# Attention: a pair's sums turned by one matmul, their reciprocals spread by a DMA through DRAM

**Trace summary.** How to read it: one execution, slowest core, us unless ns; L and a number is a source line. 1 busy time by engine, 2 the same in 40 slices (tenths; PEclk the granted TensorE clock), 3 DMA queues, 4 the chain that set the end, 5 groups by cost and what they waited for, 6 DMA issues and landing times.

```text
span 872.6 us, 15504 instructions
## 1 busy us (share of the span) xinstructions
PE 824.7 (95%) x5424; PEld 752.9 (86%) x5424; DVE 405.0 (46%) x721; ACT 270.0 (31%) x691; POOL 292.6 (34%) x217
## 2 busy tenths in 40 slices
PE   3898888988799999999999969999999999999998
PEld 2777767877698989898898869999999999999998
DVE  6877778676665554545456372122221302122120
ACT  2666566665532323232311312220110202011010
POOL 5766777665453333444346591000000000000000
PEclk9999999999999999999999989999999999999999
DMA  9464465542020000000003400000000000000000
GB/s 213 111 154 111 122 165 136 127 118 61 15 83 1 0 0 0 0 0 0 0 0 115 174 0 1 0 1 1 36 0 36 0 0 36 0 36 0 36 0 36
DMA packets 27427, 42.03 MB, mean 48 GB/s; under 512 B 3216, under 2 KB 14224, under 8 KB 27408
## 3 DMA queue, kind: packets, MB, share of 16 engines
q1 hardware_dynamic: 27408, 41.79, 17.5%
HBM read 37.06 MB, written 4.72 MB: 48 GB/s over the span
## 4 chain that ended last, share of the span: by engine, by line
PE 83%; DVE 7%; issue 4%; DMA 2%; ACT 2%; SPq 1%; DVEq 0%; POOL 0%; ACTq 0%
PE PS L331 68%; PE PS L412 4%; PE PS L351 3%; PE PS L374 3%; PE PS L386 2%; DMA KR<-in_kT 2%; DVE QS L579 2%; PE PS L519 2%; DVE NMAX L584 2%; DVE XSH L770 1%; ACT PR L858 1%; SPq L256 1%; ACT PT_LAST L875 1%; DVE XSL L772 0%; ACT PT_ODD L875 0%
## 5 line engine op out<-in xcount | busy, mean ns | idle before, releaser
L971 ACT ACTIVATE HH<-PS 128x384 fp32r<-128x384 f32 x72 | 35.4, 492 | 239.1 <-PE PS L331 239.1
L331 PE MATMUL PS<-UH,C_HI 128*128 128x384 f32 x288 | 96.3, 334 | 0.0
L331 PE MATMUL PS<-UL,C_HI 128*128 128x384 f32 x288 | 96.3, 334 | 0.0
L331 PE MATMUL PS<-HH,C_LO 128*128 128x384 f32 x288 | 96.3, 334 | 0.0
L331 PE MATMUL PS<-HH,C_HI 128*128 128x384 f32 x288 | 96.3, 334 | 0.0
L331 PE MATMUL PS<-UH,C_LO 128*128 128x384 f32 x288 | 96.3, 334 | 0.0
L331 PE MATMUL PS<-HL,C_HI 128*128 128x384 f32 x288 | 96.2, 334 | 0.0
L823 DVE SCALAR_TENSOR_TENSOR HL<-PS,HH 128x384 fp32r<-128x384 f32 x72 | 40.1, 557 | 120.1 <-ACT HH L971 120.1
L351 PE MATMUL PS<-KH,QS 128*128 128x128 f32 (+1 forms) x192 | 72.7, 385 | 15.0 <-DVE IDR L697 14.9
L584 DVE TENSOR_REDUCE NMAX<-PS 128x1 f32<-128x128 f32 (+2 forms) x144 | 69.8, 512 | 34.2 <-PE PS L351 22.2
L858 ACT ACTIVATE PR<-PS,NMAX 128x128 f32<-128x128 f32 (+3 forms) x128 | 69.2, 541 | 27.0 <-DVE NMAX L584 24.3
(11 more groups left out here) (117 smaller groups left out, 1957.6 us busy)
## 6 DMA issues: line engine op xcount, KB each, us to landing
QR<-in_qT SPq DMA_DIRECT2D x32, 288.0 KB, 4.3
KR<-in_kT SPq DMA_DIRECT2D x32, 288.0 KB, 5.4
C_RAW<-in_w_c SPq DMA_DIRECT2D x2, 3072.0 KB, 11.0
VB<-in_v SPq DMA_DIRECT2D x16, 256.0 KB, 2.7
out<-XU SPq DMA_DIRECT2D x5, 768.0 KB, 3.3
WKR_RAW<-in_w_kr SPq DMA_DIRECT2D x8, 384.0 KB, 5.8
WV_RAW<-in_w_v SPq DMA_DIRECT2D x8, 256.0 KB, 5.9
T_RAW<-in_w_t SPq DMA_DIRECT2D x8, 128.0 KB, 2.3
```

The costliest lines, as they stand in the source:

```text
L331: last = nc.tensor.matmul(o, a, b, start=start and i == 0, stop=stop and i == n - 1)
L971: nc.scalar.activation(HH[:, f, :], PS[:, f % 3, 0:TILE], ACT.Relu).then_inc(h_hi, 1)
```

**Starting point.**

| | us |
|---|---|
| median of 3 runs | 872.59 (871.1 to 873.31) |
| the profiled execution, timed | 874.47 |
| its span | 872.6 |
| TensorE busy | 824.7 (95%) |
| VectorE busy | 405.0 (46%) |
| ScalarE busy | 270.0 (31%) |
| GpSimd busy | 292.6 (34%) |
| attention, 35 to 240 us: TensorE busy | 183.63 of 205 |
| attention: granted clock | 0.98 |
| attention: share of the DMA engines | 0.43 |

**Computes.**

```python
# q, k, v: 4 x 8 heads x 576 x 64, float32
scores = scale * np.matmul(q, k.transpose(0, 1, 3, 2))
mask = block_i >= block_j                      # blocks of 64 positions
scores = np.where(mask, scores, -1000000000.0)
scores = scores - np.max(scores, axis=-1, keepdims=True)
attn = np.exp(scores)
attn = attn / (np.sum(attn, axis=-1, keepdims=True) + 1e-09)
attn_out = np.matmul(attn, v)
# channel mix: xk, xr are x mixed with x one position before
k = np.maximum(xk @ w_k, 0.0)
x = 1.0 / (1.0 + np.exp(-(xr @ w_r))) * (k * k @ w_v)
# token mix and feed-forward
h = np.maximum(x.T @ w_tok1, 0.0) @ w_tok2
u = x + h.T
out = u + np.maximum(u @ w_ch1, 0.0) @ w_ch2
```

**Modification.** The spread matmuls and the two copies are gone. In the even head of a pair TensorE turns the nine columns of sums with one matmul into nine partitions of PSUM bank 6; VectorE adds 1e-9 and takes the reciprocal there; the load queue writes the reciprocals to a scratch in DRAM (three DMAs), and reads them back with two DMAs, each of which repeats a head's 576 numbers on 64 partitions. The multiplications read that tile. The front multiplication moves from the end of the odd head into the next even head. In the load queue, the first load of values goes out ahead of the loop, and the order inside the loop is changed.

```diff
@@ -142,14 +142,13 @@
         OMU = at("OMU", o + 1440, [2, CD])
         NMAX = at("NMAX", o + 1472, [10])
         SUM = at("SUM", o + 1536, [2, 10])
-        SUMG = at("SUMG", o + 1632, [2, 10])
-        RINV = at("RINV", o + 1728, [2, 10])
-        EIGHTH = at("EIGHTH", o + 1824, [1])
-
-
-        RF = [at("RF", P3 + 29184, [2 * HT]), at("RF_LAST", TOK + 10240, [2 * HT])]
-        RBK = at("RBK", o + 1856, [HT])
-        assert o + 1856 + 4 * HT <= 212800
+        EIGHTH = at("EIGHTH", o + 1632, [1])
+        SUMG = at("SUMG", o + 1664, [P])
+        RINV = at("RINV", o + 2176, [P])
+        assert o + 2688 <= 212800
+
+
+        SPREAD = [at("SPREAD", R + 11264, [S]), at("SPREAD_LAST", TOK + 10240, [S])]
         POFF = [0, 128, 384, 768]
 
         PS = ctx.enter_context(nc.psum_tensor("PS", [P, 8, 512], F32))
@@ -164,7 +163,9 @@
         q_scaled, qk_hi, qk_lo = sem("q_scaled"), sem("qk_hi"), sem("qk_lo")
         s_ready, max_done, exp_done = sem("s_ready"), sem("max_done"), sem("exp_done")
         guard_done, rinv_done = sem("guard_done"), sem("rinv_done")
-        spread_ready, spread_kept = sem("spread_ready"), sem("spread_kept")
+        sums_turned, sums_kept = sem("sums_turned"), sem("sums_kept")
+        inverse_out, spread_in = sem("inverse_out"), sem("spread_in")
+        inverse = nc.dram_tensor("inverse", (2, 2, S), F32, kind="Internal").ap()
         t_ready, pt_ready, pv_done = sem("t_ready"), sem("pt_ready"), sem("pv_done")
         x_front_done, x_back_done = sem("x_front_done"), sem("x_back_done")
         wb_hi, wb_lo = sem("wb_hi"), sem("wb_lo")
@@ -268,6 +268,22 @@
                 sp.wait_ge(pv_done, pair * 2 - 2 + PV_FREE)
                 sp.dma_start(VB[:, s, 0:4, :], v[pair, 0:4 * P, :].rearrange("(j p) d -> p j d", p=P)).then_inc(v_in[s], 16)
                 sp.dma_start(VB[0:HALF, s, 4, :], v[pair, 4 * P:S, :]).then_inc(v_in[s], 16)
+
+            def inverses(it, s):
+
+
+                pair = it * 2 + s
+                sp.wait_ge(rinv_done, pair + 1)
+                for h in range(2):
+                    sp.dma_start(inverse[s, h, 0:4 * P].rearrange("(i q) -> i q", q=P),
+                                 RINV[4 * h:4 * h + 4, :]).then_inc(inverse_out, 16)
+                sp.dma_start(inverse[s:s + 1, :, 4 * P:S], RINV[8:9, :].rearrange("p (h q) -> p h q", h=2)).then_inc(inverse_out, 16)
+                sp.wait_ge(inverse_out, pair * 48 + 48)
+                sp.wait_ge(x_front_done, pair * 3 + XF_FREE)
+                sp.wait_ge(x_back_done, pair + XB_FREE)
+                for h in range(2):
+                    sp.dma_start(SPREAD[final(it, s)][DH * h:DH * h + DH, :],
+                                 inverse[s, h:h + 1, :].to_broadcast([DH, S])).then_inc(spread_in, 16)
 
             def weights(it):
 
@@ -281,14 +297,19 @@
             sp.dma_start(MU[:, 0, :], mu_k.rearrange("(c p) -> p c", p=P), allow_slow_non_contiguous=True).then_inc(mu_in, 16)
             sp.dma_start(MU[:, 1, :], mu_r.rearrange("(c p) -> p c", p=P), allow_slow_non_contiguous=True).then_inc(mu_in, 16)
             weights(0)
+            values(0, 0)
             with sp.Fori(1, PAIRS // 2) as it:
-                for s in range(2):
-                    values(it - 1, s)
-                    next_keys_queries(it, s)
+                values(it - 1, 1)
+                next_keys_queries(it, 0)
+                inverses(it - 1, 0)
+                values(it, 0)
+                next_keys_queries(it, 1)
                 sp.wait_ge(wb_in, it * 32)
                 weights(it)
+                inverses(it - 1, 1)
+            values(PAIRS // 2 - 1, 1)
             for s in range(2):
-                values(PAIRS // 2 - 1, s)
+                inverses(PAIRS // 2 - 1, s)
 
 
             sp.wait_ge(tok_zero, 2)
@@ -360,10 +381,7 @@
                 n = turn_count(it, head, i)
                 pe.wait_ge(exp_done, count(it, head, min(i, 4)) + 1 + E_FREE)
 
-                if head % 2 == 0 and i < 2:
-                    pe.wait_ge(spread_kept, (it * 2 + head // 2) * 2 - 1 + i + SK_FREE)
-                else:
-                    pe.wait_ge(pt_ready, n - 1 + PT_FREE)
+                pe.wait_ge(pt_ready, n - 1 + PT_FREE)
                 if i < 4:
                     first, src = POFF[i], PR[:, head % 2, :]
                     blocks = i + 1
@@ -375,18 +393,13 @@
                                             IDF[:, :], is_transpose=True, start=True, stop=True)
                 last.then_inc(t_ready, 1)
 
-            def spread(it, s, back):
-
-                pe.wait_ge(rinv_done, it * 2 + s + 1)
-                pe.wait_ge(pt_ready, turn_count(it, 2 * s + 1, 5 if back else 4) + 1 + PT_FREE)
-                for b, i in enumerate((3, 4) if back else (0, 1, 2)):
-                    for h in range(2):
-                        col = 4 * h + i if i < 4 else 8
-                        qs = slice(0, P) if i < 4 else slice(HALF * h, HALF * h + HALF)
-                        last = nc.tensor.matmul(PS[DH * h:DH * h + DH, 5 if back else 4, P * b:P * b + qs.stop - qs.start],
-                                                RINV[:, s, col:col + 1].to_broadcast([P, DH]), IDF[:, qs],
-                                                start=True, stop=True)
-                last.then_inc(spread_ready, 1)
+            def turn_sums(it, s):
+
+
+                pair = it * 2 + s
+                pe.wait_ge(exp_done, pair * 9 + 9 + E_FREE)
+                pe.wait_ge(x_front_done, pair * 3 + XF_FREE)
+                nc.tensor.matmul(PS[0:9, 6, 3 * P:4 * P], SUM[:, s, 0:9], IDF[:, :], start=True, stop=True).then_inc(sums_turned, 1)
 
             def weigh(it, s, front, i=0):
 
@@ -394,7 +407,7 @@
                 pair = it * 2 + s
                 if front:
                     pe.wait_ge(v_in[s], it * 32 + 32)
-                    pe.wait_ge(x_front_done, pair * 3 + XF_FREE)
+                    pe.wait_ge(guard_done, pair + 1)
                     i = 2
                 elif i == 3:
                     pe.wait_ge(x_back_done, pair + XB_FREE)
@@ -422,10 +435,10 @@
                     turn(it, head, i)
                     if more and i < chunks(head):
                         scores(*ahead(it, head), i)
+                    if head % 2 == 0 and i == 3:
+                        turn_sums(it, head // 2)
                     if head % 2 and i == 5:
-                        spread(it, head // 2, False)
                         weigh(it, head // 2, True)
-                        spread(it, head // 2, True)
                     if before and i in (2, 3):
                         weigh(*before, False, i + 1)
 
@@ -586,22 +599,14 @@
                                         ALU.max, negate=True).then_inc(max_done, 1)
 
             def inverse_sums(it, s):
+
                 n = it * 2 + s + 1
-                dve.wait_ge(exp_done, n * 9 + E_FREE)
-                nc.vector.tensor_scalar(SUMG[:, s, 0:9], SUM[:, s, 0:9], 1e-9, None, ALU.add).then_inc(guard_done, 1)
+                dve.wait_ge(sums_turned, n)
+                if later(it) or s:
+                    dve.wait_ge(inverse_out, n * 48 - 48)
+                nc.vector.tensor_scalar(SUMG[0:9, :], PS[0:9, 6, 3 * P:4 * P], 1e-9, None, ALU.add).then_inc(guard_done, 1)
                 dve.wait_ge(guard_done, n)
-                nc.vector.reciprocal(RINV[:, s, 0:9], SUMG[:, s, 0:9]).then_inc(rinv_done, 1)
-
-            def keep_spread(it, s, back):
-
-                pair = it * 2 + s
-                dve.wait_ge(spread_ready, pair * 2 + back + 1)
-                if back:
-                    dve.wait_ge(x_back_done, pair + XB_FREE)
-                    nc.vector.tensor_copy(RBK[:, :], PS[:, 5, 0:HT]).then_inc(spread_kept, 1)
-                else:
-                    dve.wait_ge(x_front_done, pair * 3 + XF_FREE)
-                    nc.vector.tensor_copy(RF[final(it, s)][:, :], PS[:, 4, 0:2 * HT]).then_inc(spread_kept, 1)
+                nc.vector.reciprocal(RINV[0:9, :], SUMG[0:9, :]).then_inc(rinv_done, 1)
 
             def place_of(it):
 
@@ -611,7 +616,7 @@
 
                 pair = it * 2 + s
                 dve.wait_ge(pv_done, pair * 2 + 1 + PV_FREE)
-                dve.wait_ge(spread_kept, pair * 2 + 1 + SK_FREE)
+                dve.wait_ge(spread_in, pair * 32 + 32)
                 at0 = place_of(it)
                 halves, guards = ((0, GUARD), (GUARD, SLOT)) if s == 0 else ((SLOT + GUARD, 2 * SLOT), (2 * SLOT, 2 * SLOT + GUARD))
 
@@ -620,7 +625,7 @@
                     return XU[:, bass.ds(at0 + places[0], 2 * step)].rearrange("p (h n) -> p h n", h=2)[:, :, first:first + n]
 
                 src = PS[:, 6, 0:2 * HT].rearrange("p (h n) -> p h n", h=2)
-                by = RF[final(it, s)][:, :].rearrange("p (h n) -> p h n", h=2)
+                by = SPREAD[final(it, s)][:, 0:2 * HT].rearrange("p (h n) -> p h n", h=2)
                 if s == 0:
                     nc.vector.tensor_tensor(two(halves, 1, HT), src, by, ALU.mult).then_inc(x_front_done, 2)
```

(15 more changed lines are left out.)

**Forecast.** TensorE was taken to set the attention's pace. Late keys, 10.6 us in each of 13 pairs, add 138 us; removed matmuls give 26 us back: +112 us, so 985 us, range 950 to 1,020 us.

**After the run.** Change in run time: +17.6%.

The kernel after takes 1,025.51 us (median of 4 runs, 1,024.04 to 1,027.96) against 871.85 us, a ratio of 1.1764 with the 95% interval [1.1732, 1.1797]: 153.7 us slower. The profiled execution has a span of 1,022.8 us.

The account below looks back on a forecast made before the run.

Parts of the forecast that it names:

- the trip through DRAM: Load queue, attention: the reciprocals' trip starts a whole head ahead of its use and was expected to be hidden.
- this chain: Load queue, attention: keys behind values awaiting the back product delay the odd head's third turn 10.6 us; 13 pairs, 138 us.
- the sum's closing line: Whole kernel: 138 us of late keys, with 26 us back from the removed matmuls, gives +112 us.
- its split of the late keys: GpSimd, attention: splitting the late keys could hold the next scores by another microsecond or two, pushing the time up.
- The first term: TensorE, attention: small spread matmuls go, one of about 0.3 us comes; 1.6 us a pair, 26 us back in sixteen pairs.
- The second term: VectorE, behind the late keys: cast taken as 0.8 us; no cost summed for GpSimd's weights beside it.
- The third term: TensorE, attention: granted clock, 0.98, could fall when TensorE idles and push the time up; no size given.
- The strongest way to the other side: Attention: enough work queued on TensorE and VectorE makes late keys cost nothing; about 847 us; chance of faster 0.04.

Follow-up runs that it names:

- the fastest kernel: Kernel after with keys loaded two pairs earlier, behind the reciprocals' DMAs, and GpSimd's weights behind its split of keys and queries: 850.9 us, ratio 0.9746.

**Why the prediction was right in direction and too low in size.**

The main cause of the slowdown is the load queue's order, not the trip through DRAM. Values were moved one pair ahead of the keys. They wait for TensorE's back product, and the keys of the pair after next stand behind them, so that these land 9 us after that product. With this order alone in the kernel before, spread matmuls kept, it took 1,033.4 us in place of 871.8. With the change kept and the keys loaded early enough, behind the reciprocals, it took 859.5.

The forecast named this chain, the thirteen pairs that meet it, and 10.6 us of delay in each, 138 us. That step was right. From the end of the back product to the next turn of the odd head it had 11.5 us, and 11.3 were measured in a pair where GpSimd had no weights to work on. With the two further costs taken away that are told below, the thirteen pairs took 305.5 us against 176.5 before, 129 more; with the 8 us of the removed matmuls put back, that is an estimate of 137. That TensorE's idle time also grew by 10.5 us a pair is in part luck: 12.5 of those 136 us of idle time went when GpSimd's weights were moved, and are no part of the chain.

The trip was forecast as hidden, and in the kernel after nothing waits for it. But that holds only where the queue is right. With the keys early but issued ahead of the reciprocals, VectorE waited up to 6.9 us for the tile and the kernel took 910.9 us.

The forecast was 985 us with 1,020 as its upper bound, and the time is 1,025.5. The step that failed is the sum's closing line, "with 26 us back the sum is +112 us": the term of the removed matmuls was too large, and two costs stood in it with nothing. They can be read from runs:

| term | forecast | measured | by |
|---|---|---|---|
| removed matmuls, less the new one | -26 us | -8 us | order alone, 1,033.4, to all of the change, 1,025.5 |
| GpSimd's weights beside VectorE's casts | nothing; its split of the late keys named as a risk of 1 or 2 us | +17 us | weights moved away: from 1,025.5 to 1,008.5 |
| TensorE's low clock | named, not priced | +6 us | idle time filled with useless matmuls: from 1,025.5 to 1,019.3 |

The three make 18 + 17 + 6 = 41 us, and the miss is 153.7 - 112 = 41.7. Each is known to some 4 us, so that they fit this well is luck. With both cures at once the kernel took 1,004.6 us, 21 less and not 23.

The first term rests on one row that was not like the others. The forecast took 1.55 and 0.50 us for the two groups of spread matmuls, less 0.3 for the new one. (That gives 1.75 us a pair and 28 in all; it wrote 1.6 and 26.) The 1.55 us were read in a pair where TensorE had waited 2.2 us shortly before and the granted clock was 0.50. In eleven of thirteen pairs the same group took 0.88. With that number the term is about 1.1 us a pair, an estimate of 17 us. Two kernels that differ in nothing but the change, both with early keys and GpSimd out of the way, took 863.2 and 850.9 us: 12.3 us. TensorE's busy time was 15.0 us shorter, and 2.7 came back as idle time. With late keys only 8 of these 12 us were left; why was not followed.

The second term has the same fault. The forecast took 0.8 us for the cast of the late keys in all thirteen pairs, from a pair without weights. In seven of them GpSimd works on the weights at that time, and already in the kernel before, these casts took 1.6 to 1.9 us. What the change did was to put the casts on TensorE's path. With GpSimd's weights moved, the casts of keys and queries took 0.76 and 1.30 us in every pair. The Trainium skill, GPSIMD Engine Reference, section 1 (Specifications), says that the two engines share their interfaces to SBUF and get in each other's way for some forms of VectorE's instructions; the stretched casts of this trace agree. GpSimd's own split of the keys also starts later behind the weights, and no run takes the two apart; the shorter casts, 1.9 to 2.2 us in each of seven pairs, would explain the 14.7 us by which the thirteen pairs became shorter.

The third term was named as a risk that pushes up, and rightly. The granted clock was 0.50 in the 3 us behind a wait of 12 us, the lower of the two levels (1.2 GHz), and 0.74 over the thirteen pairs. TensorE's matmuls in them took 174.6 us; as many took 143.8 in the fastest kernel, at 1.00. Of these 31 us only 6 or 7 came out when the clock was raised. The likely reason is that VectorE sets the pace behind the wait: it was busy for 2.97 of those 3 us. No run shows that by itself. The Trainium skill, TensorE: Matmul & The Clock Gate, section Terms, puts the penalty at the throttled time times the share of pulses held back. For a mean of 0.74 over 326.8 us that is an estimate of 85 us; the runs show 6. Most of the throttled time was idle time.

The strongest way to the other side, that the work queued on TensorE and VectorE would hide the late keys, did not occur: TensorE stopped at the third turn of the odd head, where the forecast had put it.

**What to carry to other kernels.**

In a queue served in order, a load is as late as the latest wait ahead of it: when a change adds or moves a load, write down for each load behind it which event it now follows and which use it must come before, by pair. Before a duration goes into a sum, look at the same row in the other pairs, and at the granted clock and GpSimd's work beside it: here one row was nearly twice the usual, and another, the cast, half of what every second pair takes. And here a new small transfer was hidden only where it stood ahead of the large ones; those could be issued pairs earlier.

**What the runs showed that was not expected.**

Low clock was nearly free here. 52 useless matmuls a pair (104 records) raised the granted clock of the attention from 0.76 to 0.97 and made the kernel 6.2 us faster, with nothing removed.

VectorE's casts depend much on what GpSimd does beside them: the three casts of the queries took 0.82 us with GpSimd idle, 1.3 us in part beside it, 2.3 us for most of the time beside it, and up to 5.97 us in the kernel with the keys ahead of the queries, where GpSimd worked throughout.

Swapping two loads of the same pair, keys ahead of queries, cost 39.6 us. It cut one wait of TensorE by 2 to 4 us and made another of 3.6 to 6.5 us, 21.3 us more idle time over thirteen pairs; the other 17.0 us are matmuls that ran longer, at a mean clock of 0.70.
